# Attention in exact chunks of 32 queries and 64 keys, as small matmuls on parts of the array

### Which function is being tuned?

```python
chunk, left_ctx, right_ctx = (32, 16, 8)
for c in range(nc):                                   # q, k, v: (4, 8, 768, 64); memory: 8 keys
    l_start = max(0, c * chunk - left_ctx)
    r_end = min(S, c * chunk + chunk + right_ctx)
    k_full = np.concatenate([mem_k, k[:, :, l_start:r_end]], axis=2)
    v_full = np.concatenate([mem_v, v[:, :, l_start:r_end]], axis=2)
    scores = scale * np.matmul(q_c, k_full.transpose(0, 1, 3, 2))
    scores = scores - np.max(scores, axis=-1, keepdims=True)
    a = np.exp(scores)
    a = a / (np.sum(a, axis=-1, keepdims=True) + 1e-09)
    out[:, :, c_start:c_end] = np.matmul(a, v_full)
x = out.transpose(0, 2, 1, 3).reshape(3072, 512)
h = x @ w_in;  g = s * np.maximum(h, 0) ** 2 + b;  x = g @ w_out      # first layer
h = x @ w2_in; g = h - np.tanh(h);                 y = g @ w2_out     # second layer
```

### Which lines change?

- A unit is four chunks of 32 queries and 64 keys, without padding keys. Each head of each chunk has a score matmul of its own: 64 rows (the head's channels) by 32 columns of the array, with 64 key columns streamed. Two units (a "duo", 256 tokens of a head pair) are handled together: 16 score matmuls, 2 transposes of 128x128, 16 context matmuls (64 rows by 64 columns, 32 query columns streamed).
- The block-diagonal queries and the inner mask are gone; only the first and last chunk of a sequence are masked, by an add to PSUM. Maximum and scaling are a reduction and a multiplication instead of one fused instruction.
- Queries, keys and values of a unit lie in one array and one transfer of 320 KB.
- A duo's work takes two steps of a pass: scores of a duo and transposes of the duo before in even steps, context in odd steps, both between up and down.
- The loops over tiles are written out on all engines.

```diff
-            def unit_scores(A, u):
...
-                wait(pe, scores_masked, UNITS * A + u - banks + 1)
-                for j in range(2):
-                    mm = pe.matmul(sc[:, j], q_at[:, c0 + j], k_at[:, c0 + j], start=True, stop=True)
+            def duo_scores(A, v):
+                loaded, count = duo_load(A, v)
+                pe.wait_ge(loaded, 32 * count)
+                if first(A):
+                    wait(pe, context_copied, v - SETS_FIRST + 1)
+                else:
+                    pe.wait_ge(probs_exp, DUOS * A + v)
+                    pe.wait_ge(context_copied, DUOS * A + max(v - 1, 0))
+                    pe.wait_ge(ident_loaded, 16)
+                sc = scores_at(A, v)
+                for i in range(2):
+                    q, k, _ = unit_parts(A, 2 * v + i)
+                    for c in range(CHUNKS):
+                        for hd in range(2):
+                            rows = slice(hd * HDIM, (hd + 1) * HDIM)
+                            mm = pe.matmul(sc[c * CHUNK:(c + 1) * CHUNK, hd, i], q[rows, c], k[rows, c],
+                                           start=True, stop=True)
                 mm.then_inc(scores_ready, 1)
...
+            def duo_transpose(A, v):
+                pe.wait_ge(probs_ready, DUOS * A + v + 1)
+                if not first(A):
+                    pe.wait_ge(context_copied, DUOS * A + v)
+                for i in range(2):
+                    mm = pe.transpose(turned_at(A, v)[:, i],
+                                      probs[:, v % P_SLOTS, i].rearrange("p h k -> p (h k)"), ident[:])
                 mm.then_inc(probsT_ready, 1)
...
-                    for hd in range(2):
-                        rows = slice(hd * HDIM, (hd + 1) * HDIM)
-                        mm = pe.matmul(ctx_at[rows, j], v_at[:, c0 + j, rows],
-                                       probsT[:, u % 2, j, hd * CP:(hd + 1) * CP], start=True, stop=True)
+            def duo_context(A, v):
+                pe.wait_ge(probsT_copied, DUOS * A + v + 1)
...
+                for i in range(2):
+                    _, _, val = unit_parts(A, 2 * v + i)
+                    for c in range(CHUNKS):
+                        for hd in range(2):
+                            rows = slice(hd * HDIM, (hd + 1) * HDIM)
+                            cols = slice(c * CHUNK, (c + 1) * CHUNK)
+                            at = slice(i * P + c * CHUNK, i * P + (c + 1) * CHUNK)
+                            mm = pe.matmul(context_at(A, v, hd)[:, at], val[rows, c], probsT[rows, v % 2, i, cols],
+                                           start=True, stop=True)
                 mm.then_inc(context_ready, 1)
...
                     if s < M and not (T0 == 0 and s < 2):
                         up(T, T0, s)
-                    if attend and s < UNITS:
-                        unit_scores(T + 1, s)
-                    if attend and 0 <= s - ATT_LAG < UNITS:
-                        unit_transpose(T + 1, s - ATT_LAG)
+                    if attend and s % 2 == 0 and s // 2 < DUOS:
+                        duo_scores(T + 1, s // 2)
+                    if attend and s % 2 == 0 and 1 <= s // 2 <= DUOS:
+                        duo_transpose(T + 1, s // 2 - 1)
+                    if attend and s % 2 == 1 and 3 <= s <= 2 * DUOS + 1:
+                        duo_context(T + 1, (s - 3) // 2)
                     if s >= DOWN_LAG:
                         down(T, T0, s - DOWN_LAG)
-                    if attend and 0 <= s - ATT_LAG < UNITS:
-                        unit_context(T + 1, s - ATT_LAG)
...
-            with pe.Fori(1, TILES - 1) as T:
+            for T in range(1, TILES - 1):
                 tile(T, 1, True)
```

More of the change, by code:

```diff
@@ L29 @@
 G = TILE // P
-CPS = TILE // CP
-DUS = CPS // 2
-UNITS = PAIRS * DUS
+CHUNKS = P // CHUNK
+UNITS = PAIRS * G
+DUOS = UNITS // 2
+Q_COLS, K_COLS, V_COLS = CHUNKS * CHUNK, CHUNKS * KEYS, CHUNKS * HDIM
+UNIT_COLS = Q_COLS + K_COLS + V_COLS
 WCOLS = D + D
 DOWN_LAG = 2
-ATT_LAG = 3
 STEPS = M + DOWN_LAG
-TRANSPOSE_LAG_FIRST = 3
-CONTEXT_LAG_FIRST = 4
 G_SLOTS = 4
[L40 to L45, removed]
+P_SLOTS = 2
+QKV_SLOTS = 6
+DUO_SLOTS = QKV_SLOTS // 2
+SETS_FIRST = 3
+TRANSPOSE_LAG_FIRST = 2
+CONTEXT_LAG_FIRST = 3
+UP_SLICES_FIRST = [5, 6, 8, 9]
+W_SPLITS_FIRST = [3, 5, 7]
+W_LO_SPLITS_FIRST = [3, 5, 7]
 W_FIRST = len(W_SPLITS_FIRST)
@@ L48, with build @@
 W_POOL = 2 * M - DOWN_LAG - 1
-assert SEQ == 2 * TILE and PAIRS == KD and M % G_SLOTS == 0 and UNITS % P_SLOTS == 0 and PAIRS == QKV_SLOTS + 1
-def build(nc, qbd, kwin, vwin, edge, inner, ident_in, sb_in, w1, w2, out):
+assert SEQ == 2 * TILE and PAIRS == KD and M % G_SLOTS == 0 and UNITS == 2 * QKV_SLOTS and 2 * KEYS == P
+def build(nc, qkv_in, edge, ident_in, sb_in, w1, w2, out):
     x2 = nc.dram_tensor("x2_scratch", (TILES, P, KD * TILE), F32, kind="Internal").ap()
@@ L95, in build @@
         h_ps = psum("h_ps", [P, 2, 512])
[L96 to L114, removed]
+        att_ps = psum("att_ps", [P, 2, 512])
+        spares = (*(y[:, n * UNIT_COLS:(n + 1) * UNIT_COLS] for n in range(2)),
+                  act_tmp[:].rearrange("p a t -> p (a t)")[:, 0:UNIT_COLS])
+        x_flat = x_raw[:].rearrange("p k t -> p (k t)")
         ident_loaded = sem("ident_loaded")
@@ L117, in build @@
         edge_loaded = sem("edge_loaded")
[L118 to L121, removed]
+        duo_loaded = [sem(f"duo_loaded{n}") for n in range(DUO_SLOTS)]
+        spare_loaded = [sem("spare_loaded0"), sem("spare_loaded1")]
         w_loaded = [sem("w_loaded_even"), sem("w_loaded_odd")]
@@ L170, in first, with unit_home, duo_load, unit_parts @@
             return isinstance(A, int) and A == 0
[L172 to L181, removed]
-            if first(A):
-                return scores_first[u % 3], probsT_first[u % 3], context_first[u % 3], 3
-            return scores, probsT_ps, context, 1
+        def unit_home(A, u):
+            if first(A) and u >= QKV_SLOTS:
+                return (*spares, qkv_sb[:, 0], qkv_sb[:, 2], qkv_sb[:, 3])[u - QKV_SLOTS]
+            return qkv_sb[:, u % QKV_SLOTS]
+        def duo_load(A, v):
+            if first(A) and v >= DUO_SLOTS:
+                return ((spare_loaded[0], 1), (spare_loaded[1], 1), (duo_loaded[1], 2))[v - DUO_SLOTS]
+            if first(A):
+                return duo_loaded[v], 1
+            before = (1, 2, 1)[v % DUO_SLOTS]
+            return duo_loaded[v % DUO_SLOTS], 2 * A - 2 + before + v // DUO_SLOTS + 1
+        def unit_parts(A, u):
+            home = unit_home(A, u)
+            q = home[:, 0:Q_COLS].rearrange("p (c n) -> p c n", c=CHUNKS)
+            k = home[:, Q_COLS:Q_COLS + K_COLS].rearrange("p (c n) -> p c n", c=CHUNKS)
+            v = home[:, Q_COLS + K_COLS:UNIT_COLS].rearrange("p (c n) -> p c n", c=CHUNKS)
+            return q, k, v
+        def attention_banks(A, v):
+            if first(A) and v % SETS_FIRST < 2:
+                n = v % SETS_FIRST
+                return acc_ps[:, 2 * n:2 * n + 2]
+            return att_ps[:]
+        def scores_at(A, v):
+            return attention_banks(A, v)[:, :, 0:2 * KEYS].rearrange("p h (u k) -> p h u k", u=2)
+        def turned_at(A, v):
+            return attention_banks(A, v)[:, 0, P:3 * P].rearrange("p (u q) -> p u q", u=2)
+        def context_at(A, v, hd):
+            rows = slice(hd * HDIM, (hd + 1) * HDIM)
+            return attention_banks(A, v)[rows, hd, P:3 * P]
         block = ctx.enter_context(nc.Block())
@@ L191, in _, with load_duo @@
         def _(sp):
[L192 to L212, removed]
+            def load_duo(A, v):
+                loaded, _ = duo_load(A, v)
+                for u in (2 * v, 2 * v + 1):
+                    if first(A):
+                        wait(sp, context_ready, {9: 1, 10: 2}.get(u, 0))
+                    elif u % 2 == 0:
+                        if isinstance(A, int) and A == 1 and v < DUO_SLOTS:
+                            sp.wait_ge(context_ready, (5, 6, 3)[v])
+                        else:
+                            sp.wait_ge(context_ready, DUOS * A + v - DUO_SLOTS + 1)
+                    sp.dma_start(unit_home(A, u), qkv_in[A, u]).then_inc(loaded, 16)
             def load_x(T):
@@ L228, in load_w_first, with load_edge, attention_loads @@
                 sp.dma_start(w_raw[:, n], w1[n]).then_inc(w_loaded[n], 16)
-            load_pair(0, 0)
-            load_pair(0, 1)
+            def load_edge(A):
+                wait(sp, scores_masked, DUOS * A)
+                sp.dma_start(edge_mask[:], edge[A]).then_inc(edge_loaded, 16)
+            load_duo(0, 0)
+            load_duo(0, 1)
             load_w_first(0)
-            load_pair(0, 2)
+            load_duo(0, 2)
             load_w_first(1)
[L235 to L249, removed]
+            for v in range(DUO_SLOTS, DUOS):
+                load_duo(0, v)
+            load_edge(1)
+            def attention_loads(A):
+                for v in range(DUOS):
+                    load_duo(A, v)
```

(98 more changed lines are left out.)

208 lines of the change are left out of this document (86 added, 122 removed).

### What does the profiler show before the change?

One profiled execution on the slowest core, in us unless ns is written; L12 is line 12 of the kernel. 1 busy time (PEld: TensorE's weight loads), 2 busy tenths in 40 slices (PEclk: granted clock), 3 DMA queues, 4 the chain that ended last, 5 costly groups with the idle time before them and its releaser, 6 DMA issues.

```text
span 1208.9 us, 19129 instructions
## 1 busy us (share of the span) xinstructions
PE 1192.5 (99%) x7056; PEld 1112.3 (92%) x7056; DVE 515.0 (43%) x1422; ACT 446.5 (37%) x1126; POOL 7.6 (1%) x7
## 2 busy tenths in 40 slices
PE   6999999999999999999999999999999999999998
PEld 5899999999999999999999999999998999999997
DVE  5775545445435445454355423232323323232322
ACT  6654434334434434344344423232222223232322
POOL 0000000000000000000000200000000000000000
PEclk9999999999999999999999999999999999999999
DMA  8353121111121110110054201010000101010000
GB/s 255 127 167 130 34 66 63 50 52 58 65 78 49 65 62 33 65 62 33 0 180 134 70 1 53 0 52 0 29 23 0 52 0 52 0 52 0 26 1 27
DMA packets 24845, 68.41 MB, mean 57 GB/s; under 512 B 2928, under 2 KB 4464, under 8 KB 24816
## 3 DMA queue, kind: packets, MB, share of 16 engines
q1 hardware_dynamic: 19920, 52.08, 12.8%
q10 hardware_dynamic: 4896, 15.94, 4.1%
HBM read 55.43 MB, written 12.58 MB: 56 GB/s over the span
## 4 chain that ended last, share of the span: by engine, by line
PE 97%; DVE 1%; ACT 1%; DMA 1%; SPq 0%; issue 0%; ACTq 0%; DVEq 0%
PE h_ps L312 16%; PE h_ps L314 15%; PE h_ps L313 15%; PE acc_ps L344 7%; PE acc_ps L345 7%; PE acc_ps L335 7%; PE acc_ps L337 7%; PE acc_ps L336 7%; PE acc_ps L343 7%; PE score_ps L279 3%; PE mix_ps L304 3%; PE mix_ps L287 2%; DMA k_sb<-kwin_in 1%; PE acc_ps L300 0%; PE acc_ps L279 0%; DVE w_lo L548 0%
## 5 line engine op out<-in xcount | busy, mean ns | idle before, releaser
L312 PE MATMUL h_ps<-x_hi,w_hi 128*128 128x384 f32 x1024 | 354.5, 346 | 2.2 <-DVE x_lo L596 1.8
L314 PE MATMUL h_ps<-x_hi,w_lo 128*128 128x384 f32 x1024 | 344.2, 336 | 0.0
L313 PE MATMUL h_ps<-x_lo,w_hi 128*128 128x384 f32 x1024 | 343.6, 336 | 0.0
L455 ACT ACTIVATE act_tmp<-h_ps 128x384 f32<-128x384 f32 x256 | 125.6, 491 | 481.5 <-PE h_ps L314 481.5
L312 PEld LDWEIGHTS h_ps<-x_hi,w_hi 128*128 128x128 f32 x1024 | 192.6, 188 | 13.3 <-DVE x_lo L596 2.0
L313 PEld LDWEIGHTS h_ps<-x_lo,w_hi 128*128 128x128 f32 x1024 | 192.6, 188 | 4.8
L314 PEld LDWEIGHTS h_ps<-x_hi,w_lo 128*128 128x128 f32 x1024 | 192.3, 188 | 0.0
L607 DVE TENSOR_TENSOR act_tmp<-h_ps,act_tmp 128x384 f32<-128x384 f32 x128 | 71.3, 557 | 272.3 <-ACT act_tmp L455 272.3
L335 PE MATMUL acc_ps<-g_hi,w_hi 128*128 128x384 f32 x512 | 179.3, 350 | 0.0
L609 DVE SCALAR_TENSOR_TENSOR act_tmp<-act_tmp,sb_sb 128x384 f32<-128x384 f32 x128 | 79.0, 617 | 232.5 <-ACT act_tmp L455 232.4
L337 PE MATMUL acc_ps<-g_hi,w_lo 128*128 128x384 f32 x512 | 171.9, 336 | 0.0
(11 more groups left out here) (61 smaller groups left out, 946.7 us busy)
## 6 DMA issues: line engine op xcount, KB each, us to landing
w_raw<-w_in ACTq DMA_DIRECT2D x28, 512.0 KB, 3.6
q_sb<-qbd_in SPq DMA_DIRECT2D x30, 384.0 KB, 3.2
v_sb<-vwin_in SPq DMA_DIRECT2D x31, 288.0 KB, 4.1
k_sb<-kwin_in SPq DMA_DIRECT2D x30, 288.0 KB, 3.8
x_scratch<-y SPq DMA_DIRECT2D x8, 768.0 KB, 3.3
x_raw<-x_scratch SPq DMA_DIRECT2D x8, 768.0 KB, 5.1
out<-y SPq DMA_DIRECT2D x7, 768.0 KB, 3.9
w_raw<-w_in SPq DMA_DIRECT2D x2, 512.0 KB, 10.2
```

The source lines that it names most:

```text
L312: pe.matmul(h, wh, x_hi[:, k], start=(i == 0), stop=False, skip_group_check=True)
L313: pe.matmul(h, wh, x_lo[:, k], start=False, stop=False, skip_group_check=True)
L314: mm = pe.matmul(h, wl, x_hi[:, k], start=False, stop=(i == KD - 1), skip_group_check=True)
L455: nc.scalar.activation(act_tmp[:, m % 2], h_ps[:, m % 2, 0:TILE], ACT.Tanh if second(T0) else ACT.Relu).then_inc(act_done, 1)
```

### How fast was the old version?

| | |
|---|---|
| time, median of 3 | 1211.68 us |
| span of the profiled execution | 1208.9 us |
| PE busy | 1192.5 us (99%) |
| PE weight loads busy | 1112.3 us (92%) |
| VectorE busy | 515.0 us (43%) |
| ScalarE busy | 446.5 us (37%) |
| chain that ended last, PE's share | 97% |
| DMA, mean | 57 GB/s |

### What did the forecast say?

TensorE was taken as the bound: a pair of units costs 2.75 us, 0.25 us more, over 42 pairs 10.5 us, with nothing for opening or loops. Expected 1221 us, 1197 to 1243 us in 8 of 10 cases.

### Did it help?

Change in run time: +2.5%.

The changed kernel takes 1241.9 us (median of 4 runs, 1241.23 to 1242.86); the kernel before took 1212.31 us in the same comparison. The ratio is 1.0252, 95% interval 1.0239 to 1.0265: slower by 29.6 us. The profiled executions have spans of 1241.1 and 1208.9 us.

A forecast was written before the change was run, and what follows sets the result against it.

The forecast's parts named there:

- TensorE's own time in attention: Seven of sixteen passes over tiles: TensorE never idle from 60 us, so its attention matmuls decide; 10.5 us more.
- The step on the scores: Scores of two units in attention: 32 records at 0.033 us each, 1.06 us, plus 0.33 us; transposes 0.23 us.
- The step on the context: Context of two units in attention: 32 records streaming 32 columns at 0.025 us, 0.80 us, plus 0.33 us.
- The way that the prediction named as the strongest to the other side: Attention matmuls on different quarters overlap, one starting every 0.020 us: 2.17 us a pair, kernel 1198 us; no separate chance given.
- The opening was set to nothing: Opening attention, waiting for loads and the softmax chain: about the same bytes in fewer, longer steps, so nothing added.
- Written-out loops cost nothing: Loops over tiles: writing them out removes no TensorE idle time, since 300 to 400 us shows none.

### Why was the prediction wrong?

The prediction was 1221 us, 1197 to 1243 us, slower with 0.65. The kernel is slower and took 1241.9 us, inside the range at its edge; but the loss is 29.6 us where about 9 us were forecast, and the reason given for it is not the reason. That direction and range hold is luck: TensorE's own matmuls, from which the loss was forecast, became cheaper.

**The main cause was left out.** The prediction counted TensorE's own time in attention and took it that TensorE stays busy. It didn't. The changed kernel issues the loads of a tile's queries, keys and values behind the store of the result before it, on one queue, and the store waits until that result has left PSUM: issued at 295.99 us, the loads from 296.36 us on, while TensorE wants them in the first step of the pass and starts only at 301.93 us. It stands 5.0 us in each of six passes, 29.8 us in all (32.0 us less the 2.2 us of a wait in the opening). Behind each it works 3.5 to 4.6 us at the lower of its two clock levels (granted clock 0.50), 0.32 us a matmul for 0.17 us, about another 1.6 us. With the loads of three duos queued ahead of the store, and nothing else changed, the kernel took 1201.9 us: 40.0 us less, and faster than the kernel before (ratio 0.9922). The kernel before had those loads behind the same store too, but they were for the tile after next: it fetched three of four head pairs a pass ahead. The two kernels show this (`load_pair(A + 1, ...)` gone, `attention_loads(T + 1)` behind `store_x2(T - 1)`); the prediction read only TensorE's part of the change.

**The step on the scores failed in size and sign.** The prediction took 0.033 us a record for 32 score records, from the old context matmuls which also stream 64 columns, and so 1.62 us for the scores and transposes of a duo (256 tokens of a head pair), against 1.30 us before. Measured: a record every 0.007 us ((0.46 - 0.235) / 31), and 0.77 us. The old context used two parts of the array in turn, the scores use eight. That parts in turn are what makes it fast is shown by the context matmuls cut into halves 32 columns wide: 64 records take 0.76 us with four parts in turn, 1.91 us with eight matmuls in a row on each part. What the width of a part adds is not settled: score matmuls 64 columns wide, on four parts of which two alternate at a time, start every 0.016 us.

**The step on the context was nearly right.** Forecast 1.13 us a duo, measured 1.26 us; before, 1.20 us. Its records come every 0.029 us, on two parts. A duo in all takes 2.03 us where 2.75 us were forecast and 2.50 us stood before. The passes agree: with the loads ahead they take 78.93 us for 81.44 us, six times 0.42 us less. The way that the prediction named as the strongest to the other side (0.020 us a record, 1198 us) was in truth the likelier one for the matmuls, and with the waits gone the kernel does take 1201.9 us.

**The opening was set to nothing and cost 7.6 us** up to the first store of a tile (124.51 us for 116.91 us, one profiled execution each), though the first pass gains on its matmuls. The first down matmul starts at 51.1 us for 40.8 us. The row of shares of the opening said that TensorE was not the bound there, and it was right not to sum its matmuls; but a duo is one long chain there, in which the context takes 1.94 us and up matmuls follow each other every 0.32 us, as at the lower clock level (though the profile gives 1.00 as the granted clock of this stretch). This pace is new: the first 24 matmuls of the layer have it, up to 45.58 us, where the kernel before had all of them 0.17 us apart. An estimate from these rows: from 31 to 46 us, where the chain that ended last runs almost wholly through TensorE, 21 such matmuls at 0.15 us more and three contexts at 1.92 us instead of 1.12 us are 5.6 us. No run changed the pace alone, so its share is not shown; the nearest is the kernel before with its loops written out, whose profile has 13 slow ones and the first store at 118.05 us, 1.1 us later. What the runs do show: with the loads ahead, cutting the context into halves brought the first store 7.4 us forward (with 12 layer matmuls at the slow pace for 22), and splitting the second slice of weights a step earlier another 3.1 us. A fourth set of banks left the median where it was (1180.6 us for 1180.2 us), and exchanging VectorE's copy and maxima brought nothing. How the 7.6 us divide in the changed kernel itself stays open.

**Written-out loops cost nothing,** as forecast: the kernel before with its loops written out took 1212.1 us beside 1210.9 us (ratio 1.0007, interval 0.9995 to 1.0018).

The sum from the profiles: 6 x 6.5 us of waits and lower clock, less 6 x 2.5 us gained by the matmuls, plus 7.6 us of the opening, is 31.6 us; the spans differ by 32.2 us, the medians by 29.6 us.

### What carries over to other kernels?

Where one engine is never idle, its own time is only half of the question: go through every queue that feeds it and ask what stands in front of the first load of each stage. A store that waits for the end of a stage, in front of the loads for the first step of the next, costs the wait for those loads each time (5.0 us here) and the lower clock behind it (about 1.6 us). Cut small matmuls so that neighbours go to different parts of the array, down to 32 columns, even at twice the number of instructions; the changed kernel with its loads ahead, its context in halves and its weights split a step earlier takes 1180.2 us, 2.6% below the kernel before.

### What did the runs show of the hardware?

- One record of an fp32 matmul on parts of 64 by 32 can start every 0.007 us with eight parts in turn, every 0.009 us with four, and every 0.027 us on a single part, at the full granted clock; the eight parts stream 64 columns, the others 32. With nothing but the order of the matmuls changed, the price of one record moves by a factor of three (0.009 us to 0.027 us).
- Twice as many instructions for the same work took 0.76 us for 1.12 us. The Trainium skill, "TensorEngine Tiling (Array Packing)", Key Properties, says that different tiles load weights and compute in parallel; the trace agrees. Its Instruction Overhead section advises not to take the tiling from a dimension that is already small; here halving 64 columns to 32, with twice the instructions, paid, and the measurement decides.
- After each idling of 5 us TensorE had eight to eleven intervals of 0.32 us instead of 0.17 us between matmuls, at a granted clock of 0.50, in passes that were busy before and after.
- In the opening of the changed kernel the matmuls are 0.32 us apart up to 45.58 us and 0.17 us from 46.53 us on, while the profile's granted clock reads 1.00 for both. The reading doesn't follow the pace there, so compare the spacing of matmuls of one shape.
